# Recurrence and feed-forward on one core: GpSimd's work on VectorE and ScalarE, second products issued later, no engine loops

### What is the reference?

```python
# x, f_logit: (2, 6080, 256); lower_bound: (256,); w_in: (256, 2048); w_out: (2048, 256)
f = lb + (1 - lb) * sigmoid(f_logit)
for t in range(6080):
    h = f[:, t] * h + (1 - f[:, t]) * x[:, t]
    y[:, t] = h
hid = y.reshape(12160, 256) @ w_in
g = where(hid >= 1, hid, where(hid <= -1, 0, (hid + 1) ** 2 / 4))
out = g @ w_out
```

### Which lines change?

GpSimd is not used any more: the gate, the four differences, the sums and the low half of `w_in` and the saving of the carry go to VectorE; for the very first span the gate goes to ScalarE (`forget_half`). The even half of `acc` is copied out by VectorE (`evacuate_even`), the odd half by ScalarE, both in the second window of a span. On TensorE the second products of H21 and H12 are issued two windows after their first ones, and those of H11 and H22 stand in other places; product `p3` of a window is issued in the next window. The loops of the engines are written out. One counter of finished terms becomes several. The loads have another order, and each output is stored one span later in SP's queue. The number of warm-up matmuls goes from 36 to 56. The diff shows the orders and the new functions; helpers that only move to another engine (`sums`, `in_low`, `forget_tile`, `t1` to `t4`, `save`) do the same arithmetic as before.

```diff
-WARM_UP = 36
+WARM_UP = 56
...
+            def load_span(q):
+                sp.wait_ge(y_terms_ready, 2 * q)
+                sp.wait_ge(carry_saved, q)
+                load(q, 0, y, x, x_loaded)
+                sp.wait_ge(t_terms_ready[0], 2 * q)
+                load(q, 0, gate, f_logit, f_loaded)
+                sp.wait_ge(t_terms_ready[1], 2 * q)
+                load(q, 1, gate, f_logit, f_loaded)
+                load(q, 1, y, x, x_loaded)
...
+            for k in range(KT):
+                for n in range(2):
+                    load_half(k, n, gate, f_logit, f_first)
+                    load_half(k, n, y, x, x_first)
+                    if k == 1 and n == 0:
+                        load_in(0)
+            load_in(1)
+            load_out(0)
+            for j in range(1, PAIRS // 2):
+                load_in(j + 1)
...
+            def forget_half(k, n):
+                act.wait_ge(sigmoid_ready, 2 * k + n + 1)
+                act.wait_ge(one_minus_ready, 1)
+                nc.scalar.activation(gate[:, k, cols], gate[:, k, cols], ACT.Identity, bias=lb[:, k:k + 1],
+                                     scale=one_minus_lb[:, k:k + 1]).then_inc(f_ready, 1)
...
+            def evacuate_odd(q):
+                cols = width(q)
+                act.wait_ge(used[H12], PAIRS * (q + 1))
+                if q:
+                    act.wait_ge(stored, 16 * q)
+                else:
                     act.wait_ge(w_out_lo_ready, PAIRS)
+                nc.scalar.copy(result[:, :, 1:2 * cols:2], acc[:, 1, :, 0:cols]).then_inc(result_ready[1], 1)
...
+            def window(q, j):
+                w, more = PAIRS * q + j, q + 1 < SPANS
+                if w:
+                    relu_chain(w - 1)
+                copy_p1(w)
+                if w:
+                    square(w - 1, H21)
+                    g_high(w - 1, H22)
+                relu_added(w, H11)
+                if w:
+                    relu_added(w - 1, H12)
+                square(w, H11)
+                copy_u2(w)
+                if j == 1 and q:
+                    evacuate_odd(q - 1)
+                if w:
+                    square(w - 1, H12)
+                    g_high(w - 1, H21)
+                    g_high(w - 1, H12)
+                if more:
+                    if j == 0:
+                        sigmoid(q + 1, 0)
+                    if j == 5:
+                        if q == 0:
+                            act.wait_ge(w_in_lo_ready, 2)
+                        even_high(q + 1)
+                    if j == 6:
+                        if q == 0:
+                            act.wait_ge(w_in_lo_ready, 5)
+                        t_pair_high(q + 1, 0)
+                    if j == 7:
+                        if q == 0:
+                            act.wait_ge(w_in_lo_ready, 6)
+                        t_pair_high(q + 1, 1)
+                copy_u3(w)
+                g_high(w, H11)
+                if more:
+                    if j == 0:
+                        sigmoid(q + 1, 1)
+                    if j == 5:
+                        odd_high(q + 1)
+                relu_added(w, H22)
+                square(w, H22)
+                if q == 0:
                     out_high(j)
+                    if j + 2 < PAIRS:
+                        in_high(j + 2)
...
-            with act.Fori(1, SPANS // 2 - 1) as i:
...
+            def evacuate_even(q):
+                cols = width(q)
+                dve.wait_ge(used[H21], PAIRS * (q + 1))
+                if q:
+                    dve.wait_ge(stored, 16 * q)
+                else:
+                    dve.wait_ge(w_out_lo_ready, PAIRS)
+                nc.vector.tensor_copy(result[:, :, 0:2 * cols:2], acc[:, 0, :, 0:cols]).then_inc(result_ready[0], 1)
...
+            def window(q, j):
+                w, more = PAIRS * q + j, q + 1 < SPANS
+                if w:
+                    activated_added(w - 1, H22)
+                if q == 0 and j + 2 < PAIRS:
+                    sums(j + 2)
+                if more:
+                    if j == 1:
+                        forget_tile(q + 1, 1)
                     if j == 3:
+                        t1(q + 1)
+                    if j == 5:
+                        t2(q + 1)
+                    if j == 6:
+                        odd_low(q + 1)
+                    if j == 7:
+                        t_pair_low(q + 1, 0)
+                add_h11(w)
+                if w:
+                    add_h12(w - 1)
+                    activated_chain(w - 1)
+                    g_low(w - 1, H22)
+                if j == 1 and q:
+                    evacuate_even(q - 1)
+                activated_added(w, H11)
+                if w:
+                    activated_added(w - 1, H12)
+                    g_low(w - 1, H21)
+                    g_low(w - 1, H12)
+                add_h22(w)
+                g_low(w, H11)
+                if more:
+                    if j == 0:
+                        forget_tile(q + 1, 0)
+                        drive(q + 1, 0)
+                    if j == 1:
+                        scan(q + 1, 0, 0)
+                    if j == 2:
+                        scan(q + 1, 0, 1)
+                    if j == 3:
+                        drive(q + 1, 1)
                     if j == 4:
+                        scan(q + 1, 1, 0)
+                        scan(q + 1, 1, 1)
                     if j == 5:
+                        t3(q + 1)
+                        t4(q + 1)
+                        save(q + 1)
                     if j == 6:
+                        even_low(q + 1)
                     if j == 7:
+                        t_pair_low(q + 1, 1)
+                if q == 0:
                     out_low(j)
+                    if j + 2 < PAIRS:
+                        in_low(j + 2)
...
-            with dve.Fori(1, SPANS // 2 - 1) as i:
...
+            def window(w):
+                j = w % PAIRS
+                p1(w)
+                p2(w)
+                if w:
+                    p3(w - 1)
+                if w > 1:
+                    second_h21(w - 2)
+                p6(w)
+                if w > 1:
+                    second_h12(w - 2)
+                if w and j != 1:
+                    second_h11(w - 1, 0)
+                p5(w)
+                if w and j == 1:
+                    second_h11(w - 1, 0)
+                p7(w)
+                if w:
+                    second_h11(w - 1, 1)
+                    second_h22(w - 1)
+                p4(w)
...
-            with pe.Fori(1, SPANS // 2 - 1) as i:
...
```

More of the change, by code:

```diff
@@ new lines, in _ @@
+            for k in range(KT):
[8 more added lines that the diff above has]
+                load_in(j + 1)
+                load_out(j)
+            for j in range(PAIRS // 2 + 1, PAIRS):
+                load_in(j)
+            load_span(1)
@@ L449, in _ @@
-            relu_added(last, H12, cols)
-            square(last, H12, cols)
-            g_high(last, H12, cols)
-            evacuate(SPANS - 1, 0, cols)
-            evacuate(SPANS - 1, 1, cols)
+            even_high(0, slice(1, 2))
+            odd_high(0)
+            for n in (1, 0, 2, 3):
+                t_high(n)
+            in_high(1)
+            for q in range(SPANS):
+                for j in range(PAIRS):
+                    window(q, j)
+            last = PAIRS * SPANS - 1
+            relu_chain(last)
@@ L599, in window @@
-                activated(w, H22, h[:, ADDED[H22], 0:cols], cols)
-                activated(w, H21, chain[:, j % 2, 0:cols], cols)
-            def span(q, cols, before, after, b, after_slot, first=False):
-                for j in range(PAIRS):
-                    window(q, j, cols, cols if j else before, after, b, after_slot, first)
+                    if j + 2 < PAIRS:
+                        in_low(j + 2)
             nc.vector.memset(zeros[:], 0.0).then_inc(zeros_ready, 1)
@@ L632, in _ @@
-            span(SPANS - 2, FULL, FULL, width(SPANS - 1), 1, 1)
-            span(SPANS - 1, width(SPANS - 1), FULL, None, None, None)
-            last = PAIRS * SPANS - 1
-            cols = width(SPANS - 1)
-            add_h12(last, cols)
-            g_low(last, H22, cols)
-            g_low(last, H21, cols)
-            activated(last, H12, h[:, ADDED[H12], 0:cols], cols)
-            g_low(last, H12, cols)
+            dve.wait_ge(one_minus_ready, 1)
+            for n in range(2):
+                drive_half(0, n)
+                scan(0, 0, n)
@@ new lines, in _ @@
+            t1(0)
+            even_low(0, slice(0, 1))
+            drive_half(1, 0)
+            scan(0, 1, 0)
+            sums(0)
+            drive_half(1, 1)
+            scan(0, 1, 1)
+            in_low(0)
+            t2(0)
+            even_low(0, slice(1, 2))
+            t3(0)
+            t_low(1, 1)
+            t4(0)
+            t_low(0, 2)
+            sums(1)
+            t_low(2, 1)
+            t_low(3, 2)
+            odd_low(0)
+            save(0)
+            in_low(1)
```

(23 more changed lines are left out.)

635 lines of the change are left out of this document (240 added, 395 removed).

### What did one profiled run look like?

How to read it: one execution, slowest core, us unless ns; L and a number is a source line. 1 busy time by engine, 2 the same in 40 slices (tenths; PEclk the granted TensorE clock), 3 DMA queues, 4 the chain that set the end, 5 groups by cost and what they waited for, 6 DMA issues and landing times.

```text
span 1094.7 us, 13000 instructions
## 1 busy us (share of the span) xinstructions
PE 1025.8 (94%) x4356; PEld 813.8 (74%) x4356; DVE 841.3 (77%) x1194; ACT 877.3 (80%) x1558; POOL 147.0 (13%) x140
## 2 busy tenths in 40 slices
PE   4779999999999989999989999998999999999997
PEld 2558777777877768777767787776777877777886
DVE  6569778778778858878867877885887887787665
ACT  3678887887887878888868788787888888888886
POOL 5642012012002001101101200200110110120000
PEclk7889999999999999999999999999999999999999
DMA  5200200210120030020020011003003002000100
GB/s 187 96 10 10 78 37 1 78 39 1 36 81 1 0 116 0 0 102 14 0 78 38 0 46 69 0 0 116 0 0 113 3 0 73 39 1 0 40 1 36
DMA packets 13248, 42.09 MB, mean 38 GB/s; under 512 B 1424, under 2 KB 2448, under 8 KB 13200
## 3 DMA queue, kind: packets, MB, share of 16 engines
q1 hardware_dynamic: 13200, 41.56, 10.4%
HBM read 29.10 MB, written 12.45 MB: 38 GB/s over the span
## 4 chain that ended last, share of the span: by engine, by line
ACT 41%; DVE 25%; issue 20%; PE 10%; POOL 3%; DMA 0%; SPq 0%; DVEq 0%; ACTq 0%; POOLq 0%
ACT g L340 15%; ACT g L352 13%; DVE h L514 11%; DVE g_lo L538 8%; ACT g_hi L356 5%; ACT part L329 4%; PE acc L646 2%; ACT part L333 2%; PE acc L648 2%; PE acc L647 2%; DVE y L486 2%; DVE y L465 1%; DVE terms_lo L509 1%; PE chain L646 1%; ACT terms_hi L321 1%
## 5 line engine op out<-in xcount | busy, mean ns | idle before, releaser
L646 PE MATMUL acc<-g_hi,w_out_lo 128*128 128x512 f32 (+1 forms) x768 | 299.8, 390 | 0.5 <-DVE g_lo L538 0.5
L647 PE MATMUL acc<-g_lo,w_out_hi 128*128 128x512 f32 (+1 forms) x768 | 298.1, 388 | 0.0
L648 PE MATMUL acc<-g_hi,w_out_hi 128*128 128x512 f32 (+1 forms) x768 | 298.0, 388 | 0.0
L533 DVE SCALAR_TENSOR_TENSOR g<-g,h 128x512 f32<-128x512 f32 (+1 forms) x288 | 193.7, 700 | 134.2 <-ACT g L352 133.4
L340 ACT ACTIVATE g<-h 128x512 f32<-128x512 f32 (+1 forms) x288 | 179.4, 628 | 140.8 <-DVE h L514 140.1
L538 DVE TENSOR_TENSOR g_lo<-g,g_hi 128x512 fp32r<-128x512 f32 (+1 forms) x384 | 267.5, 717 | 21.4 <-ACT g_hi L356 21.3
L352 ACT ACTIVATE g<-g 128x512 f32<-128x512 f32 (+1 forms) x384 | 229.1, 620 | 6.2
L356 ACT CAST g_hi<-g 128x512 fp32r<-128x512 f32 (+1 forms) x384 | 226.0, 613 | 6.2 <-DVE g L533 6.2
L646 PE MATMUL chain<-terms_hi,w_in_lo 128*128 128x512 f32 (+1 forms) x384 | 162.9, 424 | 51.5 <-ACT part L325 22.2
L646 PEld LDWEIGHTS acc<-g_hi,w_out_lo 128*128 128x128 f32 x768 | 144.8, 189 | 32.6 <-DVE g_lo L538 3.1
L647 PEld LDWEIGHTS acc<-g_lo,w_out_hi 128*128 128x128 f32 x768 | 144.8, 189 | 29.4
(11 more groups left out here) (54 smaller groups left out, 1045.9 us busy)
## 6 DMA issues: line engine op xcount, KB each, us to landing
gate<-f_logit_chunks SPq DMA_DIRECT2D x20, 512.0 KB, 4.2
y<-x_chunks SPq DMA_DIRECT2D x20, 512.0 KB, 6.2
out_chunks<-result SPq DMA_DIRECT2D x10, 1024.0 KB, 4.3
w_in_f<-w_in_pairs SPq DMA_DIRECT2D x8, 256.0 KB, 7.0
w_out_f<-w_out_pairs SPq DMA_DIRECT2D x8, 256.0 KB, 4.6
out_chunks<-result SPq DMA_DIRECT2D x2, 960.0 KB, 4.2
gate<-f_logit_chunks SPq DMA_DIRECT2D x4, 240.0 KB, 4.1
y<-x_chunks SPq DMA_DIRECT2D x4, 240.0 KB, 4.5
```

The costliest lines, as they stand in the source:

```text
L533: nc.vector.scalar_tensor_tensor(out=g[:, t, 0:cols], in0=g[:, t, 0:cols], scalar=1.0, in1=src, op0=ALU.min, op1=ALU.max).then_inc(g_ready ...
L646: nc.tensor.matmul(dst, w_lo, v_hi, start=start, stop=False, skip_group_check=more)
L647: nc.tensor.matmul(dst, w_hi, v_lo, start=False, stop=False, skip_group_check=more)
L648: return nc.tensor.matmul(dst, w_hi, v_hi, start=False, stop=stop, skip_group_check=more)
```

### What were the times without the change?

| | |
|---|---|
| median of 3 runs (lowest, highest) | 1098.74 us (1098.66, 1099.0) |
| the profiled execution | 1096.54 us, its span 1094.7 us |
| TensorE busy | 1025.8 us (94%), 4356 matmuls |
| VectorE busy | 841.3 us (77%) |
| ScalarE busy | 877.3 us (80%) |
| GpSimd busy | 147.0 us (13%) |
| DMA | 42.09 MB, mean 38 GB/s |

### What happened to the run time?

Faster: a run takes 5.4% less time than it did.

| | before | changed |
|---|---|---|
| median (lowest, highest) | 1098.7 us (1098.64, 1099.0) | 1038.63 us (1038.54, 1039.6) |
| profiled execution, its span | 1096.54, 1094.7 | 1038.57, 1036.8 |
| TensorE, VectorE, ScalarE busy | 94, 77, 80% | 97, 85, 85% |

The ratio is 0.9455, 95% interval 0.9438 to 0.9471. The forecast was 1040, range 1019 to 1063.

A forecast was written before the change was run, and what follows sets the result against it. TensorE was taken to bound the middle, something else the first span. Loops (-14), fewer middle stalls, first span (-15) and last span (+1.5) gave a span of 1036.4, profiled 1038.2, plus 2.2: 1040 us; range 1019 to 1063.

The forecast's parts named there:

- The likeliest case: Whole kernel: savings at loop ends, middle windows and first span give 1040 us; chance 0.62.
- Loops, -14: Three loop-turn ends in spans 1 to 10 vanish when loops are written out, saving about 14 us.
- The step that carried 2.2 from the old kernel's profiled execution to the new median: End of the sum: median taken 2.2 us above the profiled execution, so 1038.2 becomes 1040.
- Twelve matmuls instead of nine: Middle windows: p7 stands twelve matmuls behind p6, not nine, so copy_u2 is on time with 1.9 us to spare.
- Middle spans, 83.2: Spans 1 to 10: 1.6 us of stalls each over 81.6, ten spans 832 us instead of 876.4.
- The gate: VectorE's gate of 1024 elements, moved from GpSimd: between 0.6 and 1.2 us, as no row shows it.
- First span, -15: Start to window 8: VectorE is the bound, first product at about 15.6, copy_p1 of window 8 at 113, not 128.4.
- Why the first span was long before: First span of the old kernel: copy_p1 comes at 26.78 since ScalarE waits behind GpSimd's next sums.
- ScalarE late by VectorE's slowing: Middle spans before: GpSimd slows VectorE (g_low 1.55 us), ScalarE waits for it, copy_u2 is late; 4.7 us lost a span.
- Last span, +1.5: End of the program: 15 more second-product matmuls remain after the last window, 91.4 us instead of 89.9.
- Rival 1: Windows with moved work: VectorE sets the pace, a span keeps losing 4.7 us, not 1.6; 1071 us, chance 0.13.
- Rival 2: Nothing stalls with fast gates: 0.3 us a span and 6 less at the start; 1021 us, chance 0.12.

The follow-up runs named there:

- experiment 1: Kernel before, with only its loops written out as straight code: 1081.38 us, ratio 0.9841.
- experiment 2: Changed kernel with second products back in their old places and acc copied out in the next span's first window: 1058.79 us, ratio 0.9635.
- Experiment 6: Kernel before with loops written out, plus ScalarE's high halves of w_in moved to the ends of windows 0, 1 and 2: 1083.45 us.
- experiment 5: Changed kernel with sums and low halves of the input weights for windows 2 to 7 back on GpSimd: 1036.55 us, ratio 0.9429.
- experiment 8: Changed kernel with both the edits of experiment 4 and experiment 5: 1025.83 us, ratio 0.934.
- Experiment 3: Changed kernel with GpSimd's work put back: gates 1031.65 us; differences 1047.56; both, with second products in their old places, 1059.15.
- experiment 4: Changed kernel with VectorE's second gate moved to the end of window 2 and first input term to the end of window 1: 1030.09 us.

### Why was the prediction right, and where its steps were off?

The likeliest case came true: loops, stalls in the middle and the start were the three places where the time was, and each gave most of what was forecast. That the total is so close is partly luck. `copy_p1` of window 88 came at 945.47 (945.0) because the first span gave 3.4 too little and the ten middle spans 2.9 too much; the end of the span came at 1036.8 (1036.4). And the reason given for the gain in the middle is not the one that the runs show. By experiment the whole of 60.1 divides so: loops 17.4 (experiment 1), second products in their new places 20.2 (experiment 2), and the remaining 22.5, which no run isolates, are what is left, above all the new order on ScalarE and VectorE and the new start: of the 22.8 that the profiles of experiments 1 and 2 differ by in their spans, 12.65 lie in the ten middle spans and 11.7 before window 8, and 1.5 are given back at the end.

- **Loops, -14.** Right in the profile (14.95 less between windows 8 and 88). The step that carried 2.2 from the old kernel's profiled execution to the new median was wrong: the distance is there only with the loops, as far as one profiled execution of each kernel can tell. The forecast of 1040 stood on it; without it the sum is 1038.2, and 1038.57 was measured in the profiled execution.
- **Twelve matmuls instead of nine.** The prediction took the late `copy_u2` as what the middle loses and gave as the cure that `p7` stands further from `p6`. Experiment 2 has nine matmuls there and no such wait in the middle either. With the second products one window later TensorE gains something else: the low halves of g are long ready (124 waits of its weight loads for them in experiment 2), and the copy of `acc` no longer stands ahead of the gates.
- **Middle spans, 83.2.** 82.91. The layout by hand holds: windows without moved work have no stall, and the copies of `chain` are on time. The stall at window 1 was taken as 1.3 with the slow gate and 0.1 with the fast one; it is 0.9 in the mean of the ten. The step named the wrong time for TensorE: H11 stands ahead of `p7` in this window and is due at 6.12, not 6.8. That slip hid behind the gate, which is not 1.2 but 0.73 from start to start, so the copy is earlier as well. No copy of ScalarE is late there. Window 7 loses 0.1, not 0.5, window 5 loses 0.3, not 0.1 to 0.2, and window 6 nothing: it is `copy_u3` behind the 1024-wide high half of window 5 that comes latest.
- **The gate.** Bounds 0.6 and 1.2; measured 0.81 alone, 0.73 to the next operation. The two elements a cycle of the Trainium skill's page "VectorE: DVE Perf Modes", which the prediction cites, are nearer than the upper bound, 0.13 over the lower one. An operation that needs the gate's result starts another 0.21 later, a term that the sum did not have.
- **First span, -15.** Measured -12.0 (116.41 against 128.42), so 3.4 less than forecast. First product 17.14, not 15.6: ScalarE's gate is 0.79 long, not the 0.6 of a sigmoid, and VectorE's term waits for it (2.2 us in three places). VectorE starts its first operation of window 0 at 24.25, 1.05 later than the 23.2 laid out. From there to window 8's copy 92.2 pass, 9.2 of them idle, where about 11 had been left for waits and the way to the copy. What VectorE does took about 83, not 78.4, and this term is the one that was sized too small: the 81 operations 49.2 (46.2), since a pair of `g_low` takes 1.40 in one record, not 1.2; the recurrence 16.4 (14.8); weights 17.6 (17.4), with the sums at 1.05 a set as guessed.
- **Why the first span was long before.** The prediction blamed ScalarE's waiting behind GpSimd's sums. Experiment 6 bears out that such a wait lengthens its window, and experiments 5 and 8 have GpSimd do these sums with a first span of 91.8 and 90.7; that those waits were the whole of the difference to 101.7 stays argued.
- **ScalarE late by VectorE's slowing.** This step read the trace rightly and drew too much from it. Experiment 3 shows the slowing at work (0.8 in window 5 of a middle span, 3.6 before window 8), but also that GpSimd's leaving as a whole brings nothing, since the gates cost VectorE as much. What brought the gain is, by what is left over, the order on three engines.
- **Last span, +1.5.** 91.3 against 91.4.

Rival 1 (VectorE sets the pace) is seen in one window of eight: a span loses 1.3 over TensorE's 81.6, 0.9 of it at window 1, not 4.7. Rival 2 (nothing stalls) needed another place for two operations, and is what experiments 4 and 8 are.

### What carries over to other kernels?

Where one engine's products wait for the last results of another, issue them a round later, when their inputs are long ready: here that was worth 20 us with no operation less. Don't take the wait that tops the list for the thing that your edit removes: here the wait for `copy_u2` went with another part of the change, and only a kernel with that one part put back showed it. Work put between windows should stand behind, not ahead of, the additions that other engines wait for; moving two operations by a window was worth 8.5 us. Judge an engine's help by what it does to its neighbour in that place: of GpSimd's three jobs, each put back alone, the gates made the kernel 7.0 faster, the weights 2.1 faster and the differences 8.9 slower.

### What did the runs show of the hardware?

- The end of an engine loop's turn cost 4.6 to 5 us in the profile. The medians differ by 2.9 us more than the profiles (17.4 against 14.5 for three ends), with one profiled execution of each kernel.
- A VectorE operation of 512 elements with two inputs in SBUF takes 1.5 to 2.6 us beside GpSimd's tensor operations, against 0.67 to 0.69 alone. With the gates on GpSimd one such operation a span was caught (1.49 at 619.48, beside a gate from 618.44), and the kernel was still 7.0 faster. Which one is slowed differs: the input term that ran from 618.15, with two inputs in SBUF, kept its 1.21, and the gate that GpSimd began beside it at 618.44 took 2.00, against 1.20 for the gate at 616.49; so it was in every middle span.
- ScalarE's identity with a scale and a bias for each partition took 0.79 for 480 elements, a sigmoid 0.60.
- A VectorE operation that needs the result of the gate just before it started 0.94 after it, one that does not 0.73.
- In window 0, TensorE at the lower clock level for most of 18 us cost the program nothing that could be measured.
